# Delta-rule attention: beta moved to the columns of the triangular system, one query product for both groups, and a new order of the slot

**Profile.** The page is one execution under the profiler, slowest core; times in us unless marked ns, Lnnn a source line. Parts: engine busy times, 40 slices in busy tenths (PEclk is TensorE's granted clock), DMA queues, the critical chain, the costliest instruction groups (busy, mean ns, idle before and its releaser), DMA issues. The chain is left out here.

```text
span 1031.6 us, 24856 instructions
## 1 busy us (share of the span) xinstructions
PE 951.0 (92%) x9363; PEld 806.4 (78%) x9364; DVE 577.3 (56%) x1097; ACT 490.1 (48%) x874; POOL 282.2 (27%) x263
## 2 busy tenths in 40 slices
PE   5899999999998899999999999999951799999996
PEld 3688888888887688888888888888840588889886
DVE  6677777777764576545545445454435334544443
ACT  4577777777766465444434444344420223333331
POOL 5766666666661000000000000000000222233332
PEclk9899999999999899999999999999985899999999
DMA  5122232332213696675665756756559886771250
GB/s 147 48 53 81 79 82 80 78 83 79 66 30 91 196 313 244 215 245 183 229 229 198 247 199 211 244 183 229 203 194 390 321 291 252 279 276 37 92 218 13
DMA packets 97276, 178.72 MB, mean 173 GB/s; under 512 B 7866, under 2 KB 66546, under 8 KB 97200
## 3 DMA queue, kind: packets, MB, share of 16 engines
q1 hardware_dynamic: 93968, 170.33, 48.8%
q0 software_dynamic: 2944, 6.75, 2.0%
q10 hardware_dynamic: 288, 0.56, 0.1%
HBM read 111.09 MB, written 68.92 MB: 174 GB/s over the span
## 5 line engine op out<-in xcount | busy, mean ns | idle before, releaser
L974 DVE TENSOR_TENSOR g<-r 128x512 f32<-128x512 f32 x96 | 66.5, 692 | 177.4 <-ACT r L912 177.1
L912 ACT ACTIVATE r<-bank_d 128x512 f32<-128x512 f32 x96 | 57.4, 598 | 211.4 <-PE bank_d L1023 211.4
L1377 POOL MEMSET xg<- 128x393 f32 x1 | 0.4, 428 | 455.3 <-POOLq L767 455.3
L463 DVE TENSOR_TENSOR yh<-bank_a,ch 128x512 f16<-128x512 f32 x144 | 92.5, 683 | 47.6 <-PE bank_a L591 47.4
L1021 PE MATMUL bank_d<-xh,wi_l 128*128 128x512 f32 x288 | 114.9, 399 | 4.1 <-DVE wi_l L956 4.0
L1021 PE MATMUL bank_d<-gh,wo_l 128*128 128x512 f32 x288 | 113.0, 392 | 0.0
L1022 PE MATMUL bank_d<-xl,wi_h 128*128 128x512 f32 x288 | 112.8, 392 | 0.0
L1023 PE MATMUL bank_d<-xh,wi_h 128*128 128x512 f32 x288 | 112.6, 391 | 0.0
L1022 PE MATMUL bank_d<-gl,wo_h 128*128 128x512 f32 x288 | 112.3, 390 | 0.0
L1023 PE MATMUL bank_d<-gh,wo_h 128*128 128x512 f32 x288 | 112.2, 390 | 0.0
L338 ACT ACTIVATE P<-bank_a 128x512 f16<-128x512 f32 x120 | 65.5, 600 | 61.6 <-PE bank_a L609 61.6
(11 more groups left out here) (182 smaller groups left out, 2131.9 us busy)
## 6 DMA issues: line engine op xcount, KB each, us to landing
er<-w SPq DMA_DIRECT2D x48, 512.0 KB, 5.1
w_high<-eh SPq DMA_DIRECT2D x48, 512.0 KB, 2.6
w_low<-el SPq DMA_DIRECT2D x48, 512.0 KB, 3.7
w1h<-w_high SPq DMA_DIRECT2D x8, 1536.0 KB, 6.6
w1l<-w_low SPq DMA_DIRECT2D x8, 1536.0 KB, 10.4
w2h<-w_high SPq DMA_DIRECT2D x8, 1536.0 KB, 14.4
w2l<-w_low SPq DMA_DIRECT2D x8, 1536.0 KB, 18.8
x_rows<-row SPq DMA_DIRECT2D x24, 196.5 KB, 3.3
```

Source lines behind the costliest of these rows:

```text
L463: nc.vector.tensor_tensor(even(heads(yh[:, l - 1], g), l), packed(g, l), even(ch[:, l + 1, :].unsqueeze(1), l).broadcast_to([128, H, C // ...
L912: nc.scalar.activation(r[:, f % 2], bank[:, f % 4, :], ACT.Relu).then_inc(r_done, 1)
L974: nc.vector.tensor_tensor(g[:, f % 2], r[:, f % 2], r[:, f % 2], ALU.mult).then_inc(g_done, 1)
```

**Starting point.**

| | before |
|---|---|
| time, median of 3 | 1032.2 us (1031.87 to 1033.67) |
| time of the profiled execution | 1033.44 us |
| its span | 1031.6 us |
| TensorE matmul busy | 951.0 us (92%) |
| VectorE busy | 577.3 us (56%) |
| ScalarE busy | 490.1 us (48%) |
| GpSimd busy | 282.2 us (27%) |
| mean granted TensorE clock | 0.965 of full |

**Computes.**

```python
# B, H, S, D = 4, 8, 768, 48
k_n = k / (np.linalg.norm(k, axis=-1, keepdims=True) + 1e-06)
state = np.zeros((B, H, D, D), dtype=np.float32)
for t in range(S):
    kt, vt, bt = (k_n[:, :, t], v[:, :, t], beta[:, :, t, None])
    y[:, :, t] = np.einsum('bhd,bhde->bhe', q[:, :, t], state)
    v_old = np.einsum('bhde,bhd->bhe', state, kt)
    state = state + bt[:, :, :, None] * np.einsum('bhd,bhe->bhde', kt, vt - v_old)
# then: x = relu(y @ w_in) ** 2 @ w_out, and 8 experts chosen by token on x
```

**Patch.** Keys are scaled by beta no longer before they are transposed. The transposed keys are there once (`kqT` holds keys and queries, without the scaled keys), the Gram product uses them on both sides, and VectorE multiplies each head's part by mask and by beta of its row when it moves it out of PSUM: one operation a head instead of one for two heads. So beta stands on the other side of the triangular system: the right side is no longer scaled by beta, and the keys of the state update are scaled instead, by a reciprocal norm times beta (one more small operation on VectorE). ScalarE copies the transposed keys in two operations instead of four. The product of queries and state is issued for both groups together, with the output rows of the second group swapped between the partition halves. The order of each engine's program changes.

```diff
@@ gpsimd @@
-    if s >= 1:
-        pool.wait_ge(kT_ready, s * 4)
-    normalised(s, kn[:, :, :, 0:D]).then_inc(kn_done, 1)
-    pool.wait_ge(kn_done, s + 1)
-    nc.gpsimd.tensor_tensor(kb[:, :, :, 0:D], kn[:, :, :, 0:D], per_head(beta[:, s, :]), ALU.mult).then_inc(kb_done, 1)
+    if s >= 1:
+        pool.wait_ge(kT_ready, s * 2)
+    normalised(s, kn[:, :, :, 0:D], 3).then_inc(kn_done, 1)
...
-    nc.gpsimd.tensor_tensor(bv[:].rearrange("p (h d) -> p h d", d=D), vraw[:, s % 2, :].rearrange("p (h d) -> p h d", d=D),
-                            betar[:, s, :].unsqueeze(2).broadcast_to([128, G * H, D]), ALU.mult).then_inc(bv_done, 1)
+    nc.gpsimd.tensor_scalar(bv[:], vraw[:, s % 2, :], RES, None, ALU.mult).then_inc(bv_done, 1)
@@ gpsimd order @@
-    high_part(t, 0)
     values(t - 1)
     high_part(t, 1)
     keys(t + 1)
     squares(t + 2)
     low_part(t)
+    advance(t - 2)
     state_keys(t)
-    advance(t - 2)
+    high_part(t + 1, 0)
@@ scalar @@
-    for j in range(2 * half, 2 * half + 2):
-        act.wait_ge(kT_ready, s * 4 + j + 1)
-        nc.scalar.activation(kqT[:, s % 2, 2 * j:2 * j + 2, 0:2, :],
-                             bank[:, kT_bank(s, j), :].rearrange("p (a k t) -> p a k t", a=2, k=2), ACT.Copy).then_inc(kT_out, 1)
+    act.wait_ge(kT_ready, s * 2 + half + 1)
+    nc.scalar.activation(kqT[:, s % 2, PAIRS * half:PAIRS * half + PAIRS, 0, :],
+                         bank[:, kT_bank(s, half), :].rearrange("p (a t) -> p a t", t=C), ACT.Copy).then_inc(kT_out, 1)
@@ scalar order @@
+    r0_half(t - 1)
     pt_copy(t - 1, 6)
-    kT_copy(t + 1, 0)
     p_copy(t, 1)
     x0_copy(t - 1)
+    kT_copy(t + 1, 0)
     kT_copy(t + 1, 1)
     pt_copy(t, 1)
     p_copy(t, 2)
     pt_copy(t, 2)
-    roots(t + 2)
     p_copy(t, 3)
     pt_copy(t, 3)
     p_copy(t, 4)
+    roots(t + 2)
+    o_copy(t - 1, 0)
     pt_copy(t, 4)
-    o_copy(t - 1, 0)
-    base_copy(t + 1, 0)
+    o_copy(t - 1, 1)
     p_copy(t, 5)
     pt_copy(t, 5)
-    o_copy(t - 1, 1)
+    base_copy(t + 1, 0)
     base_copy(t + 1, 1)
-    r0_half(t)
@@ vector @@
+    nc.vector.tensor_tensor(nrm[:, 5 + s % 2, :], inv, beta[:, s, :], ALU.mult).then_inc(keys_scaled, 1)
...
     for hh in range(2):
-        h0 = H * g + 2 * a0 + hh
         dve.wait_ge(gram_ready, s * 8 + 2 * part + hh + 1)
-        nc.vector.tensor_tensor(aq[:, 0:2 + w:1 + w, h0:h0 + 3:2, :].rearrange("p k a t -> p a k t"),
-                                bank[:, gram_bank(s, part, hh), :].rearrange("p (a k t) -> p a k t", a=2, k=2),
-                                cf[:, 256:512].rearrange("p (k t) -> p k t", k=2).unsqueeze(1).broadcast_to([128, 2, 2, 128]),
-                                ALU.mult).then_inc(gram_out, 1)
+        for a in range(2):
+            h = H * g + 2 * (a0 + a) + hh
+            last = nc.vector.scalar_tensor_tensor(aq[:, 0:2 + w:1 + w, h, :], bank[:, gram_bank(s, part, hh), 256 * a:256 * a + 256].rearrange("p (k t) -> p k t", k=2),
+                                                  beta[:, s, h:h + 1], cf[:, 256:512].rearrange("p (k t) -> p k t", k=2), ALU.mult, ALU.mult)
+        last.then_inc(gram_out, 1)
@@ vector order @@
-    r0(t - 1)
     merge(t, 1)
-    norms(t + 2)
     merge(t, 2)
     resid(t - 1)
+    norms(t + 2)
     gram(t + 1, 0)
+    merge(t, 3)
     solved(t - 1)
-    merge(t, 3)
     gram(t + 1, 1)
     state(t - 1)
     gram(t + 1, 2)
...
     gram(t + 1, 3)
     base(t + 1, 0)
     merge(t, 5)
+    base(t + 1, 1)
     inverse_norms(t + 2)
-    base(t + 1, 1)
     merge(t, 6)
+    r0(t)
@@ tensor @@
-    for j in range(2 * half, 2 * half + 2):
...
-        for a in range(2):
-            for k, src in enumerate((kn, kb)):
-                last = nc.tensor.transpose(bank[:, kT_bank(s, j), (2 * a + k) * 128:(2 * a + k + 1) * 128],
-                                           src[:, 2 * j + a].rearrange("p h d -> p (h d)"), ident)
-        last.then_inc(kT_ready, 1)
+    pe.wait_ge(kn_done, s + 1)
+    if s >= 1:
+        pe.wait_ge(baseT_out, s * G - G + half + 1)
+    for a in range(PAIRS):
+        last = nc.tensor.transpose(bank[:, kT_bank(s, half), C * a:C * a + C], kn[:, PAIRS * half + a].rearrange("p h d -> p (h d)"), ident)
+    last.then_inc(kT_ready, 1)
...
-def out_state(s, g):
+def out_state(s):
...
     for a in range(PAIRS):
-        for hh in range(2):
-            rows = slice(HALF * hh, HALF * hh + D)
-            mm(bank[rows, 6 + g, C * a:C * a + C], st[rows, s % 2, PAIRS * g + a, :], qT[rows, PAIRS * g + a, :],
-               start=a == 0, stop=False, skip_group_check=True)
+        for g in range(G):
+            for hh in range(2):
+                rows, dst = slice(HALF * hh, HALF * hh + D), HALF * (hh ^ g)
+                mm(bank[dst:dst + D, 6 + g, C * a:C * a + C], st[rows, s % 2, PAIRS * g + a, :], qT[rows, PAIRS * g + a, :],
+                   start=a == 0, stop=False, skip_group_check=True)
@@ tensor order @@
-    ax(t - 1)
     gram(t + 1, 0)
     merge_p(t, 2)
     apply_inverse(t - 1, r1h, r1h_out, x1_ready)
     merge_y(t, 3)
     gram(t + 1, 1)
+    merge_p(t, 3)
     state(t - 1)
-    merge_p(t, 3)
+    merge_y(t, 4)
     gram(t + 1, 2)
-    merge_y(t, 4)
-    out_state(t - 1, 0)
+    out_state(t - 1)
     gram(t + 1, 3)
     merge_p(t, 4)
     out(t - 1, 0)
     merge_y(t, 5)
+    out(t - 1, 1)
     base(t + 1, 0)
-    out_state(t - 1, 1)
     merge_p(t, 5)
-    out(t - 1, 1)
+    base(t + 1, 1)
     merge_y(t, 6)
-    base(t + 1, 1)
     ks(t)
-    merge_p(t, 6)
     merge_y(t + 1, 1)
     kT(t + 2, 0)
+    merge_p(t, 6)
+    kT(t + 2, 1)
     merge_p(t + 1, 1)
     apply_inverse(t, r0h, r0h_out, x0_ready)
-    kT(t + 2, 1)
     merge_y(t + 1, 2)
+    ax(t)
```

More of the change, by code:

```diff
@@ L70, in attention @@
         beta = sb("beta", [128, NS, G * H])
-        betar = sb("betar", [128, NS, G * H])
         kraw = sb("kraw", [128, 3, G * DM])
@@ L74, in attention @@
         ksq = sb("ksq", [128, G * DM])
-        nrm = sb("nrm", [128, 5, G * H])
+        nrm = sb("nrm", [128, 7, G * H])
         kn = sb("kn", [128, G * PAIRS, 2, HALF])
-        kb = sb("kb", [128, G * PAIRS, 2, HALF])
         kst = sb("kst", [128, 2, G * H, D])
@@ L81, in attention @@
         bv = sb("bv", [128, G * DM])
-        kqT = sb("kqT", [128, 2, G * PAIRS, 3, 128])
+        kqT = sb("kqT", [128, 2, G * PAIRS, 2, 128])
         qT = sb("qT", [128, G * PAIRS, 128])
@@ L104, in attention @@
         ksq_done, sum_done, root_done, newton, norm_done = (sem(n) for n in ("ksq_done", "sum_done", "root_done", "newton", "norm_done"))
-        kn_done, kb_done, bv_done, kst_done = (sem(n) for n in ("kn_done", "kb_done", "bv_done", "kst_done"))
+        kn_done, keys_scaled, bv_done, kst_done = (sem(n) for n in ("kn_done", "keys_scaled", "bv_done", "kst_done"))
         kT_ready, kT_out, gram_ready, gram_out = (sem(n) for n in ("kT_ready", "kT_out", "gram_ready", "gram_out"))
@@ L127, in kT_bank @@
         def kT_bank(s, j):
-            return 2 + j % 2 if s else (0, 1, 6, 7)[j]
+            return 2 + j if s else j
         def heads(t, g, n=H):
@@ L173, in load_q @@
                 for hh in range(2):
-                    sp.dma_start(kqT[HALF * hh:HALF * hh + D, s % 2, :, 2, :], qt[hh][s].rearrange("d (a t) -> d a t", t=C)).then_inc(q_loaded[s % 2], 16)
+                    sp.dma_start(kqT[HALF * hh:HALF * hh + D, s % 2, :, 1, :], qt[hh][s].rearrange("d (a t) -> d a t", t=C)).then_inc(q_loaded[s % 2], 16)
             def load_qT(s):
@@ L190, in store @@
                     for hh in range(2):
-                        sp.dma_start(xT[tile].rearrange("(a h d) t -> h d a t", h=2, d=D)[hh], yT[HALF * hh:HALF * hh + D, g]).then_inc(xT_stored, 16)
+                        sp.dma_start(xT[tile].rearrange("(a h d) t -> h d a t", h=2, d=D)[hh ^ g], yT[HALF * hh:HALF * hh + D, g]).then_inc(xT_stored, 16)
             load_k(0)
@@ L229, in squares, with normalised @@
                 nc.gpsimd.tensor_tensor(ksq[:], kraw[:, s % 3, :], kraw[:, s % 3, :], ALU.mult).then_inc(ksq_done, 1)
-            def normalised(s, dst):
+            def normalised(s, dst, row):
                 return nc.gpsimd.tensor_tensor(dst, kraw[:, s % 3, :].rearrange("p (a h d) -> p a h d", h=2, d=D),
-                                               per_head(nrm[:, 3 + s % 2, :]), ALU.mult)
+                                               per_head(nrm[:, row + s % 2, :]), ALU.mult)
             def keys(s):
@@ L249, in state_keys @@
                     pool.wait_ge(st_ready, (s - 1) * G)
-                normalised(s, kst[:, s % 2].rearrange("p (a h) d -> p a h d", h=2)).then_inc(kst_done, 1)
+                pool.wait_ge(keys_scaled, s + 1)
+                normalised(s, kst[:, s % 2].rearrange("p (a h) d -> p a h d", h=2), 5).then_inc(kst_done, 1)
             def values(s):
@@ L284, in _ @@
             nc.gpsimd.memset(kn[:, :, :, D:HALF], 0.0).then_inc(pool_set_up, 1)
-            nc.gpsimd.memset(kb[:, :, :, D:HALF], 0.0).then_inc(pool_set_up, 1)
             squares(0)
```

(48 more changed lines are left out.)

**Forecast.** The prediction took TensorE's gapless row to bound the attention stage; 0.5 us from transposes and 0.6 from the query product, summed as 1.1 to 1.2 us times 12 slots, about 14 us, gave 1018.5 us, range 1009 to 1030.

**After the run.** Faster: a run takes 0.59% less time than it did.

| | before | after |
|---|---|---|
| time, median of 7 runs | 1032.35 us | 1026.48 us (1023.49 to 1029.9) |
| ratio | | 0.9941, 95% interval 0.9927 to 0.9955 |
| profiled execution, its span | 1033.44 us, 1031.6 us | 1026.02 us, 1024.2 us |
| TensorE matmul busy | 951.0 us | 931.4 us |
| VectorE busy | 577.3 us | 593.5 us |

The kernel became 5.9 us (0.6%) faster, where 14 us had been forecast. TensorE is relieved of 19.6 us of busy time, and the attention stage is only 4.7 us shorter.

What follows compares the result with a forecast made beforehand.

Steps and rivals of the forecast that it cites:

- TensorE has no free time, so its saved work counts: Attention stage: TensorE's blocks follow without a gap, so a microsecond taken from its row is worth up to 12 us.
- The eviction's size: VectorE's Gram parts: four operations of about 0.37 us, 1.5 us a part for 1.28, so 0.8 us more a slot.
- Half the transposes, 0.87 us, of which 0.5 would come through: TensorE: eight of sixteen key transposes a slot go, 0.87 us; 0.5 counted, as ScalarE's key copies end before the first Gram product.
- The merged query product, 1.0 us, of which 0.6 would come through: TensorE's state-times-query product: 32 instructions in about 1.05 us instead of 2.06 if four quarters run side by side; 0.6 counted.
- The sum: Attention stage: 1.1 to 1.2 us a slot times 12 slots, about 14 us gained.
- upper bound of 22 us: Attention stage: 1.9 us of TensorE a slot from transposes and query product, 22 us in all at most.
- GpSimd lighter by 1.5 us or more, off the path: GpSimd loses 1.5 us or more of work, which is off the path.
- The strongest way to the slow side: Quarters overlap only two by two; Gram evictions and base-mask stalls cost about 0.5 us a slot net: 1038 us; slower: 0.10.

**Why the predicted gain was too large: VectorE's evictions took over the middle of the slot.**

The main cause of the measured outcome: TensorE's removed work did shorten its row of blocks, but from the first to the fourth Gram product a chain through VectorE now sets the pace, and the four evictions with beta made that chain 1.30 us longer a slot (8.66 to 9.96 us). Against it stand 0.98 us gained between the keys-times-state block and the first Gram product and 0.69 us behind the fourth: 0.37 us net in a slot of 25.70, 4.7 us up to the start of the dense stage, and 5.9 us of the 1032.35 us in the median. With the short evictions put back in the changed kernel (beta left out) a slot took 24.23 us in place of 25.33. So the evictions cost 1.10 us a slot, three quarters of what the kernel would otherwise have gained (1.47 us from 25.70 to 24.23). With beta moved and nothing else, in the old order, the stretch between the Gram products took 9.81 us, so its growth does not come from the new order.

Point by point:

- **TensorE has no free time, so its saved work counts.** True of the kernel before, and too short a view: VectorE was nearly as tight there. Its timeline before, first part of that stretch (start us, duration us):

```profile
163.80 1.29 DVE L442 TENSOR_TENSOR aq<-bank_a,cf 128x512 f32<-128x512 f32 x2 [0.65 <-PE bank_a L562]
165.01 1.01 DVE L489 SCALAR_TENSOR_TENSOR x<-bank_a,x 128x384 f32<-128x384 f32 x2
165.94 1.28 DVE L463 TENSOR_TENSOR yh<-bank_a,ch 128x512 f16<-128x512 f32 x2
167.14 1.28 DVE L442 TENSOR_TENSOR aq<-bank_a,cf 128x512 f32<-128x512 f32 x2
168.33 0.61 DVE L498 COPY stn<-bank_a 128x192 f32<-128x192 f32 x2
```

  VectorE has no idle time from 163.80 to 168.94; the second eviction is over at 168.42, and the third Gram product starts at 168.56. Both engines were the limit at once, with about 0.1 us between them. The forecast took "a stretch where TensorE is packed" for "a stretch that only TensorE sets".

- **The eviction's size.** The forecast put a part (the two or four operations of one Gram product) at 1.5 us in place of 1.28, so 0.8 us more a slot, but its sum of 0.5 and 0.6 us had no term of its own for that: the only allowance was the 0.4 us struck from the query product's 1.0 us. VectorE's timeline after, in the same stretch:

```profile
161.45 0.94 DVE L406 TENSOR_REDUCE nrm<-ksq 128x16 f32<-128x768 f32 x1
162.31 1.65 DVE L439 SCALAR_TENSOR_TENSOR aq<-bank_a,beta,cf 128x256 f32<-128x256 f32 x4
163.87 1.28 DVE L459 TENSOR_TENSOR yh<-bank_a,ch 128x512 f16<-128x512 f32 x2
...
166.00 1.66 DVE L439 SCALAR_TENSOR_TENSOR aq<-bank_a,beta,cf 128x256 f32<-128x256 f32 x4
167.56 0.62 DVE L494 COPY stn<-bank_a 128x192 f32<-128x192 f32 x2
```

  From start to start of what follows, a part holds VectorE for 1.56 us (162.31 to 163.87, and 166.00 to 167.56) where it was 1.19 to 1.21 us (163.80 to 165.01, 167.14 to 168.33), so 0.36 us more, 1.4 us for four. The forecast compared a pitch (the time from one start to the next) of four operations with the end-to-end duration of 1.28 us of two that overlap. Three of the four parts lie on the chain, 1.1 us, and the rest of the 1.30 us is about 0.2 us that the first eviction starts later behind its Gram product (1.43 us after it in place of 1.23), since the sum of squares (`TENSOR_REDUCE`) was moved ahead of it. This was the step that failed: 1.30 us lost where 0.4 us had been put.

- **Half the transposes, 0.87 us, of which 0.5 would come through.** Too low: the stretch fell from 8.75 to 7.77 us, 0.98 us. ScalarE's copies end it, as forecast, but the reason for the cut was wrong: a pair of them stood behind the copies of the first solution before as well. ScalarE works without a gap from the halves of the right side (`r0h`) to the last key copy in both kernels, and one pair of key copies, 0.95 us from start to start, is gone from that row. In the old order, with the halved transposes, the stretch was 8.11 us, so of the 0.98 us the order gave 0.34.

- **The merged query product, 1.0 us, of which 0.6 would come through.** The product shrank in full: 32 instructions in 1.09 us, where 16 took 1.08. Put alone into the kernel before, it gave 0.43 us a slot and 1028.34 us (ratio 0.9955, 0.9939 to 0.9972). There the missing block uncovered merge 5's own wait for its mask. In the changed kernel the block is missing from the stretch behind the fourth Gram product, which fell by 0.69 us and holds a wait of 0.34 us for the second base mask. The product alone gave a slot of 25.27 us and the whole change one of 25.33 us, so all that came with beta and the new order is worth nothing in a slot; the two kernels' intervals overlap (the ratio of the whole change is 0.9927 to 0.9955).

- **The sum.** 0.5 and 0.6 us make 1.1 us, and nothing in the forecast stands for its upper end of 1.2. Its upper bound of 22 us is nearer 23 (1.9 us in 12 slots). Neither changes the outcome.

- **GpSimd lighter by 1.5 us or more, off the path.** Off the path, yes. One multiplication (1.47 us) went, but the one by a constant that replaced a product of two tensors takes 2.13 us for 1.48. GpSimd's busy time fell by 14.1 us, about 1.2 us a slot.

- **The new order.** The forecast gave it no weight of its own, and without it the change would have been a loss. With beta on the columns and the merged product, but in the old order, the kernel took 1049.58 us, 17 us slower than before (ratio 1.0164, 1.0147 to 1.0181); the new order is worth 23 us on top of it. Most of this is one collision: in the old order VectorE's second base mask began 0.05 us after GpSimd's keys and took 1.97 us in place of 0.68, and TensorE waited 1.13 us for it in nearly every slot. With nothing but a wait added that holds GpSimd's keys back until the mask is written, the same kernel took 1034.67 us. The new order puts the mask ahead of the reciprocal norms, and thus ahead of what releases the keys. The Trainium skill, "SBUF — State Buffer", section "SBUF: two separate sides", says that VectorE operations with two SBUF inputs and GpSimd operations that read SBUF share a port pair as an exclusive lock, and that the later one blocks in full. The mask reads two SBUF tensors, and the trace agrees: the mask ends at 163.31 us, 0.55 us after the keys (162.76), where it takes 0.68 us apart from them. When the mask begins first, GpSimd pays instead; timelines of VectorE and of GpSimd in the kernel before:

```profile
177.02 0.63 DVE L453 TENSOR_TENSOR PT<-ah,ch 128x1024 f16<-128x1024 f16 x1
...
177.18 1.79 POOL L232 TENSOR_TENSOR kn<-kraw,nrm 128x768 f32<-128x768 f32 x1 [0.61 <-DVE nrm L429]
```

- **The strongest way to the slow side** named evictions and stalls on base masks at 1038 us. Its premise, that the quarters would not overlap, was wrong, but its mechanism was the one that took most of the gain.

TensorE's hole of 0.89 us ahead of the fourth Gram product is a wait for the eviction, and does not come from the place of its neighbour, the first product of merge 4. With that block moved into the hole a slot took 25.33 us as before, and the hole was split into 0.66 and 0.31 us.

What stays open: the profiled executions differ by 7.4 us, of which 4.7 us lie ahead of the dense stage. The dense stage's matmuls take 412.4 us in both, and the routed stage, from its first matmul to its last, takes 250.7 us before and 247.7 us after, although the change does not touch it. Why is not known, and with 1023.49 to 1029.9 us over seven runs it may be scatter.

**What to carry to other kernels.**

Before counting saved work of a packed engine, add up the next engine's row between the same two semaphores: if it has no idle time there either, the saving is worth only the difference between the two rows, and work moved to that second engine comes back as time (here 1.30 us a slot for 1.4 us of longer evictions). Compare pitches with pitches; four operations of half the size cost 1.56 us where two cost 1.20. When a small operation is inserted on VectorE, look at what it delays against GpSimd: the mask took 0.63 us when it began 0.16 us before GpSimd's keys, and 1.97 us when it began 0.05 us after them.

**What the runs showed of the hardware.**

- Four quarters of TensorE's array (two row halves by two column halves) in turn: 32 f32 instructions of 48x48 by 128 columns in 1.09 us, where 16 that alternate between two of the quarters take 1.08 us.
- A VectorE mask that reads two SBUF tensors took 1.97 us when it began 0.05 us after a GpSimd multiplication, and 0.68 us apart from it. When it begins first, GpSimd pays instead: in the kernel before the mask started at 177.02 and took 0.63 us, and the keys from 177.18 took 1.79 us, against 1.47 us elsewhere.
- GpSimd's multiplication of 128x768 f32 by a constant took 2.13 us; one of two tensors of that size, with a broadcast factor, took 1.48 us.
- With the old order, one of eight TensorE waits of 1.10 to 1.13 us was followed by a stretch at a mean granted clock of 0.57, and that slot took 2.0 us more (28.97 for 26.96 us); the other seven were not. The changed kernel's longest wait from 75 to 254 us is 0.89 us, and its granted clock is 1.00 there.
